# A fused attention and mixture-of-experts kernel on one core: the next slot's rows are turned between the two layers

**Trace summary.** The page is one execution under the profiler, slowest core; times in us unless marked ns, Lnnn a source line. Parts: engine busy times, 40 slices in busy tenths (PEclk is TensorE's granted clock), DMA queues, the critical chain, the costliest instruction groups (busy, mean ns, idle before and its releaser), DMA issues.

```text
span 1035.7 us, 30228 instructions
## 1 busy us (share of the span) xinstructions
PE 891.5 (86%) x13019; PEld 628.5 (61%) x13019; DVE 499.0 (48%) x1019; ACT 331.0 (32%) x556; POOL 63.2 (6%) x78
## 2 busy tenths in 40 slices
PE   5277878778766299899999997999999999999998
PEld 4266767667755177777777785444546455464564
DVE  3998798888953732223222222665161441614300
ACT  1223333333443232222222221554151432514300
POOL 1000000000000111111110102110100100000000
PEclk9965576665565589999999998999999999999999
DMA  9758788867688778868867712110100100000000
GB/s 233 199 150 251 204 234 229 231 186 214 193 263 254 262 294 332 318 226 311 311 232 290 268 54 66 50 31 5 58 1 17 46 9 23 1 20 12 8 26 29
DMA packets 104516, 158.97 MB, mean 153 GB/s; under 512 B 24304, under 2 KB 77552, under 8 KB 104000
## 3 DMA queue, kind: packets, MB, share of 16 engines
q1 hardware_dynamic: 79904, 122.83, 37.5%
q10 hardware_dynamic: 20960, 23.41, 7.4%
q0 software_dynamic: 3520, 10.82, 3.6%
HBM read 163.49 MB, written 40.70 MB: 197 GB/s over the span
## 4 chain that ended last, share of the span: by engine, by line
PE 69%; DVE 13%; DMA 6%; issue 5%; SPq 3%; ACT 2%; POOL 0%; ACTq 0%; DVEq 0%
PE kqs_bank L564 12%; PE s_bank L579 12%; PE s_bank L533 10%; PE bank L579 6%; PE bank L564 6%; PE kqs_bank L522 4%; PE bank L522 3%; DMA W<-w_parts 3%; DVE prod L851 3%; DVE T_inst L854 3%; PE kqs_bank L404 2%; PE bank L390 2%; PE bank L415 2%; PE s_bank L426 2%; PE kqs_bank L435 2%
## 5 line engine op out<-in xcount | busy, mean ns | idle before, releaser
L533 PE MATMUL s_bank<-W,hT 128*128 128x384 f16 x744 | 126.0, 326 | 10.2 <-DVE hT L1054 7.8
L564 PE MATMUL kqs_bank<-xT,WI 128*128 128x512 f16 x576 | 132.0, 383 | 1.1 <-DVE xT L1073 1.1
L579 PE MATMUL s_bank<-WO,gT 128*128 128x384 f16 x768 | 126.9, 326 | 0.0
L533 PEld LDWEIGHTS s_bank<-W,hT 128*128 128x128 f16 x744 | 71.1, 98 | 56.0 <-issue 8.6
L579 PEld LDWEIGHTS s_bank<-WO,gT 128*128 128x128 f16 x768 | 75.1, 98 | 49.0
L564 PEld LDWEIGHTS kqs_bank<-xT,WI 128*128 128x128 f16 x576 | 56.0, 99 | 71.0 <-DVE g L1082 3.2
L1084 DVE TENSOR_TENSOR gT<-g,gT 128x512 f16<-128x512 f32 x96 | 66.5, 692 | 65.7 <-ACT gT L769 65.7
L769 ACT CAST gT<-g 128x512 f16<-128x512 f32 x96 | 59.3, 618 | 83.3 <-DVE g L1082 83.3
L522 PE MATMUL kqs_bank<-xsT,W 128*128 128x128 f16 x1152 | 68.9, 222 | 1.3 <-issue 1.3
L390 PE MATMUL bank<-KQ 48*32 48x64 f32 x1536 | 47.9, 295 | 25.0 <-issue 17.2
L522 PEld LDWEIGHTS kqs_bank<-xsT,W 128*128 128x128 f16 x1152 | 67.6, 100 | 1.9 <-issue 1.5
(11 more groups left out here) (143 smaller groups left out, 1039.0 us busy)
## 6 DMA issues: line engine op xcount, KB each, us to landing
W<-w_parts SPq DMA_DIRECT2D x248, 384.0 KB
stage<-in_w SPq DMA_DIRECT2D x112, 192.0 KB, 3.8
w_parts<-parts SPq DMA_DIRECT2D x112, 192.0 KB, 3.2
KQ<-in_kq SPq DMA_DIRECT2D x48, 192.0 KB, 6.0
KV<-in_kv SPq DMA_DIRECT2D x24, 384.0 KB, 6.8
y_sorted<-ys ACTq DMA_DIRECT2D x31, 192.0 KB, 4.8
x_rows<-Y_sb ACTq DMA_DIRECT2D x96, 48.0 KB, 3.0
x_homes<-x_rows SPq DMA_DIRECT2D x24, 192.0 KB, 4.9
```

The lines of the kernel that those rows point to most:

```text
L533: m = pe.matmul(b[:, 0:DM], hT[:, j % 2, ph, fi * P:(fi + 1) * P], w2h(j % NW, pw)[:, fi, :], start=(fi == 0 and t == 0), stop=(fi == KF - ...
L564: m = pe.matmul(bank[2 + t % 3][:], wi(pw)[:, kd, fi * P:(fi + 1) * P], xT[:, n % 2, px, kd], start=(kd == 0 and i == 0), stop=(kd == KD - ...
L579: m = pe.matmul(bank[5 + t % 3][:, 0:DM], gT[:, n % 2, pg, fi, a * P:(a + 1) * P], wo(pw)[:, fi, :], start=(fi == 0 and i == 0), stop=(fi ...
```

**Old kernel.**

| what | us |
|---|---|
| runs, median of 3 | 1044.16 |
| lowest, highest | 1040.71, 1049.49 |
| the profiled execution, its device time | 1037.78 |
| its span, first to last instruction | 1035.7 |
| its slot loop, first transpose to last layer 2 | about 359 to 637 |

**Reference program.**

```
logits = x @ w_gate
expert_idx = np.argmax(logits, axis=1)
gate_w = softmax(logits)[arange(N), expert_idx]
for e in range(8):                       # the stage of the change
    xe = x[expert_idx == e]
    h = np.maximum(xe @ w1[e], 0.0)      # 384 -> 1024, layer 1
    out[mask] = gate_w[mask, None] * (h @ w2[e])   # 1024 -> 384, layer 2
h = out @ w_in                           # 384 -> 2048
return (h * sigmoid(h)) @ w_out
```

**Change tried.** In each of the three instruction lists the block for slot j + 1 is moved. On PE the transposes come behind both halves of layer 1 and ahead of layer 2's waits. On ACT the cast comes behind the two ReLUs, and on DVE behind the two low halves of `hT`. On ACT and DVE it still stands ahead of the splitting of a late piece and of the eviction of `ys`. Nothing is added or removed, and no wait is changed.

```diff
@@ PE, the slot loop
             for j in range(SLOTS):
-                if j + 1 < SLOTS:
-                    transpose_x(j + 1)
                 pe.wait_ge(xs_lo, j + 1)
                 pe.wait_ge(w_load[0][j % NW], 16 * NS * (j // NW + 1))
...
                     m.then_inc(l1_mm, 1)
+                if j + 1 < SLOTS:
+                    transpose_x(j + 1)
                 b = bank[6 + j % 2]
                 pe.wait_ge(w_load[1][j % NW], 16 * NS * (j // NW + 1))
@@ ACT, the slot loop
             for j in range(SLOTS):
-                if j + 1 < SLOTS:
-                    cast_x(j + 1)
                 for h in range(2):
                     act.wait_ge(l1_mm, 2 * j + h + 1)
...
                     act.activation(hT[:, j % 2, 0, h * 512:(h + 1) * 512], bank[2 + h + 2 * (j % 2)][:], ACT.Relu).then_inc(h_hi, 1)
+                if j + 1 < SLOTS:
+                    cast_x(j + 1)
                 for i in late_in(j):
                     split_late(i)
```

**Outcome.** The edit hardly moved the run time (-0.44%).

| | before | changed |
|---|---|---|
| median of 20 runs, us | 1042.03 | 1038.22 |
| lowest, highest | 1033.99, 1049.49 | 1031.24, 1047.97 |
| ratio, 95% interval | 1 | 0.9956, [0.9938, 0.9975] |
| the profiled execution | 1037.78 | 1040.03 |
| its span | 1035.7 | 1038.3 |

The changed kernel is 0.44% faster, 4.6 us (2.6 to 6.5 by the interval). The ratio leaves out the changed kernel's slowest execution (1047.97 us), which counts as a slow run, so it differs a little from the two medians, which lie 3.8 us apart. Yet of the two profiled executions the changed one is the slower. So the two traces tell each step's waits, but their difference is not the change.

The account below looks back on a forecast made before the run. The slot loop was taken as bound by TensorE, busy 260.86 of 278.00 us. The terms summed to a 4.1 us gain, giving 1040.1 from the median or 1038.3 from the middle of all four times; forecast 1039, range 1031 to 1047.

Parts of the forecast that it names:

- step 3: At the start: slot 0's layer 1 begins 3.5 us earlier, slot 1's layer 2 at 377.7 instead of 379.1, gain 1.4 us.
- rival B: Chance 0.18: the start gives nothing, as slot 1's weights land 1.4 us later than taken; gain 2.7 us, time 1040.5.
- Step 1: An ordinary slot: the move costs nothing, transposes take 0.33 us wherever they stand, the cast has 2.2 us of room; sum 0.
- E: Chance 0.06: transposes cost more between the layers; from 0.14 us per slot no gain is left, at the upper bound 1057.
- F: Chance 0.04: slower, as the casts are late; 15 us for half a microsecond of excess in 30 slots, 1055.
- Step 2: Slots with a piece of the final weights: the 0.47 us cast leaves the chain ahead of layer 2; waits 7.8 to 5.0 us.
- The count of six: Layer 2's waits for DVE's low half of hT: six of them were to become 0.47 us shorter each.
- Step 4: Weight reload bursts: they move earlier with their triggers, so the gain lives through them; slot 22's wait can take 0.1 us.

Follow-up runs that it names:

- the last pair of runs: Changed kernel with final-weight pieces split behind the next slot's casts, plus all transposes at the old place (0.9940) or slot 0 alone in the old order (0.9900).
- the one with five additions: Changed kernel with five extra DVE additions per slot between the low halves of hT and the next rows' cast; ratio 1.0236 to the kernel before.

**Why the prediction came out as it did.**

**The size of the whole** was right, 4.1 us against 4.6 (2.6 to 6.5), and 1039 against 1038.2. It was not right by all of its terms, and in part it was luck: without step 3's 1.4 us the same sum gives 2.7, rival B's figure, which lies in the measured interval too.

**Step 1** held in what it worked out. An ordinary slot costs nothing more, the transposes take 0.33 us between the layers, and the cast's room, put at 2.2 us, measures 2.3. Rivals E and F are out. (The late pieces are stored in slots 1 and 2, not 1 to 4; nothing hangs on it.) Whether the transposes' new place brings a gain of its own, which step 1 put at nothing, is open, as the last pair of runs shows.

**Step 2** held to the digit in slots 11 to 23, whose waits are 0.47 us shorter in all six profiles with the casts moved and the splitting in its old place (the one with five additions aside), and with the weights' waits gone it held in all seven. In slots 5 and 8 a wait for weights just before can hide part or all of it. The count of six was the first profile's; where slot 8's weights come in time, a seventh wait stands there and is shortened too, so the term is 2.8 to 3.3 us.

**Step 3** failed, in the step "L1(1) runs 372.2 to 376.2 ... gain 1.4 us". Its first half held: L1(0) began 2.05 us behind T(0) (2.1 forecast). The clock rose at 365.6, 8.0 us behind T(0), where 6.7 was reckoned, so that L1(0) took 7.0 us in the timeline instead of 6.3 and TensorE was at slot 1 13.3 us behind T(0) instead of 12.7. (Over the eight profiles with the early start L1(0) took 5.5 to 7.0 us, never the 8.0 of a whole run at the low clock.) The landing of layer 1's weights was mis-sized: it was read from bytes moved. In the changed kernel the SP queue had moved half of slot 1's 3.1 MB by 369.6:

```profile
q1 hardware_dynamic: 559, 1.55, 96.7%
```

(by queue, 365.6 to 369.6 us, with nothing in the 4 us ahead), but L1(1) was released at 372.1. How many of these bytes were layer 1's is not in the count. In the six profiles with an early start, without the two with SP's wait removed or five additions, that release came 14.2 to 15.7 us behind T(0), where I had 12.9. The early TensorE so waits 1.2 to 3.7 us, and behind the two waits of 3.5 us and more the clock fell. The other half of the load was late too: L2(1) of the changed kernel was released 19.2 us behind T(0), where I had 17.1 to 18.3. L2(1) behind T(0): 19.5, 19.5, 19.8, 20.0, 20.1 and 20.7 us in the six profiles with the old start, and 19.0, 19.2, 20.0, 20.2, 21.3 and 21.4 us in the six with the new one. That is 19.9 and 20.2 on the mean: the term is about 0, not 1.4. It is rival B's outcome and its condition, late weights, but not by its reasons. B put the delay down to the stores on ACT's queue, q10; in 369.6 to 373.6 us, around the release of L1(1), that queue moved nothing. And B had no price for the clock.

The Trainium skill (DMA: Bandwidth & Descriptors, "Anatomy of one DMA") puts a fixed part of about 2 us on a transfer, most of it the confirmation of the last byte, for transfers issued by GpSimd. Here 2.5 us lie between the half of the bytes and the release, on SP's queue; that these are the same thing is not shown.

**Step 4** held in its sign and not in its precision. Bursts move with their triggers (slot 4 in the run without SP's waits), but their waits scatter by about as much as the change is worth: 4.4 and 6.3 us before, 8.7 and 7.4 changed, 5.0 to 8.8 in the other versions that reload, the one with five additions aside. The stretches from the last issue to the landing, from which step 4 took 9.65 and 9.88 us, had a third in the same trace:

```profile
431.03 11.76 DMA W<-w_parts
```

In the changed kernel they are 10.00 to 12.21 us, in its second profile 9.80 to 10.28.

**What took the place of step 3's 1.4 us** is not shown, and it may be nothing: step 2 gives 2.8 to 3.3 us, which lies inside the measured 2.6 to 6.5. Two things can carry more. One is the transposes' place in slots 1 to 30, whose worth beside the split pieces is up to 4 us without a known cause. The other is the clock. Nine waits of 2.03 us for DVE stand in four profiles with the old place of the casts, and two of them, both in one execution, are followed by a fall of 1.7 us; nine waits of 1.55 to 1.57 us stand in six profiles with the new place, and none is followed by a fall. By these counts three such slots would be worth 3 x 2/9 x 1.7 = 1.1 us, an estimate; two of nine against none of nine can also be chance. I had priced a wait at its length only.

**What to carry to other kernels.**

Work for the next step that stands first in an engine's list lengthens every chain that comes late on that engine; put it behind what the present step waits for, after working out how much room its own reader leaves. An early start is worth only what the next resource allows: read when the following step's data lands, from the end of a wait where there is one, and not from bytes moved. Where a single pair of profiles differs by more than the change can be worth, take second profiles and compare wait by wait.

**What was not expected of the hardware.**

A TensorE wait can cost 1.4 to 1.7 us beyond itself. Behind waits of 2.49, 2.58, 2.79, 2.92, 3.22, 3.50 and 3.67 us the granted clock fell to 0.50, and the next layer took 5.5 to 5.8 us instead of 4.06 to 4.18. Behind one of 2.48 us, in the run with the transposes at the old place and the pieces split late, it did not; of two of 2.37 us one was followed by a fall. It did not fall either behind one of 2.04 us for weights. Behind waits of 2.03 us for DVE it fell in two of nine cases, behind those of 1.55 to 1.57 us in none. The executions of one kernel so differ by several such falls: the four of one execution of the kernel before are 6.5 us of its 288.6 us loop, where another has 276.9 and none. And they differ ahead of the loop, too: T(0) starts at 354.3 us in one of these and at 359.3 in the other, and between 351.7 and 361.9 over all profiles.
